# A fused attention, token-mixing and channel-mixing kernel: channel stage written out, two staging buffers, four output buffers

### What does this kernel compute?

```python
# attention: B, H, S, D = 2, 8, 768, 64
scores = q @ k.T / sqrt(D) + bias(slope of the head, distance)
keep = (key < n_global) | (0 <= rel) & (rel < n_local)          # 8 and 96
a = softmax(where(keep, scores, -1e9)); attn = a @ v
# first block: x is attn as (2, 768, 512)
h = relu(x @ w_in)                                              # 512 -> 1024
u, v = h[..., :512], h[..., 512:]
v_n = (v - mean(v)) / sqrt(var(v) + 1e-6)
x = (u * (w_spatial @ v_n + b_spatial[:, None])) @ w_out        # 768 x 768, 512 -> 512
# second block
u = x + (x.T @ U @ V).T                                         # rank 32 over the 768 tokens
out = u + relu(u @ w_ch1) @ w_ch2                               # 512 -> 2048 -> 512
```

### What does the change do?

The channel stage is written out instead of looped, and its first transposes and its first `hidden` stand inside the tail of the second batch; the second batch's `expand` calls stand between the first `hidden` and `down` calls, and the copy of tokens into `ust` is gone. Tiles 0 to 5 use two staging buffers for queries and keys in turn, with semaphores of their own; in the mixing part the three units of a round are placed differently among the other work on PE, ACT and DVE. There are four output buffers, and each of the first three output banks is signalled on its own. The loads of the second-half weights wait for the second batch's gate and projection instead of for its tokens.

```diff
+        turned_at = place[0]
...
+        qk_odd = sb("qk_odd", [P, 2, NP, SPAN, TURN])
...
-        qk_early = sb("qk_early", [P, 2, NP, SPAN, TURN])
+        qk_even = sb("qk_even", [P, 2, NP, SPAN, TURN])
...
-        ys = sb("ys", [P, 2, DM])
+        ys = [sb(f"ys{j}", [P, DM]) for j in range(2)]
...
-        place[0] = second_half_at
+        place[0] = turned_at
         uT = hi_lo("uT", [P, CM, TB * P])
         hT = hi_lo("hT", [P, 2, TB * P])
-        ust = sb("ust", [P, TB, DM])
+        ys += [sb(f"ys{j}", [P, DM]) for j in range(2, TB)]
+        assert place[0] <= gv_at
+        place[0] = gv_at
         w1.append(hi_lo("w1b", [P, CM, CHUNK]))
-        w2.append(hi_lo("w2b", [P, HF, DM]))
-        assert place[0] <= second_half_end, place[0] - second_half_end
+        w2b_hi = sb("w2b_hi", [P, HF, DM], F32R)
+        assert place[0] <= second_half_end
+        place[0] = second_half_at
+        w2.append([w2b_hi, sb("w2b_lo", [P, HF, DM], F32R)])
+        assert place[0] <= turned_at
...
-        def h_ps(t, wide):
-            return ps[:, (6 if wide else 2) + t % 2, :]
+        def h_ps(t):
+            return ps[:, 2 + t % 2, :]
 
         def uT_ps(j):
-            return ps[:, 6 + j % 2, :]
+            return ps[:, 2 + j % 2, :]
+
+        def h1_ps(f):
+            return ps[:, (4, 7)[f % 2], :]
 
         def y_ps(j):
-            return ps[:, 2 + j, :]
+            return ps[:, (0, 1, 5, 6)[j], :]
...
+            return qk_late if tile >= NT else qk_odd if tile % 2 else qk_even
+
+        def qk_signal(tile):
+            return "_loaded1" if tile < NT and tile % 2 else "_loaded0"
+
+        def qk_count(tile):
+            return 64 * sum(qk_signal(t) == qk_signal(tile) for t in range(tile + 1))
...
-                if tile:
-                    wait(sp, "qk_turned", tile)
+                if tile >= 2:
+                    wait(sp, "qk_turned", tile if tile >= NT else tile - 1)
...
-            with sp.Fori(0, NB) as tb:
-                for j in range(TB):
-                    wait(sp, "y_ready", tb * TB + j + 1)
-                    sp.dma_start(out_d[bass.ds(tb * TB + j, 1), :, :].rearrange("a p n -> (a p) n"),
-                                 ys[:, j % 2, :]).then_inc(s[f"stored{j % 2}"], 16)
-            for a in range(2):
-
-                sp.wait_ge(s[f"stored{a}"], 16 * (B * NT // 2 + 1))
+            for m in range(B * NT):
+                wait(sp, "y_ready", m + 1)
+                sp.dma_start(out_d[m, :, :], ys[m % TB][:, :]).then_inc(s[f"stored{m % TB}"], 16)
+            for j in range(TB):
+                sp.wait_ge(s[f"stored{j}"], 16 * NB)
...
-            pool.wait_ge(s["qk_loaded"], 128)
+            pool.wait_ge(s["q_loaded0"], 64)
...
-            wait(pool, "u_ready", B * NT)
-            for n in range(middle, len(chunks)):
+            wait(pool, "gate", B * NT)
+            for n in range(middle, ready["ch1", 1]):
                 split_chunk(n)
-            with pool.Fori(1, NB) as tb:
-                wait(pool, "u_transposed", tb * TB)
-                for j in range(TB):
-                    pool.tensor_copy(ust[:, j, :], tokens[:, bass.ds(tb * TB + j, 1), :].rearrange(
-                        "p a n -> p (a n)")).then_inc(s["u_staged"], 1)
+            pool.wait_ge(s["x2_sum"], B * NT)
+            for n in range(ready["ch1", 1], len(chunks)):
+                split_chunk(n)
...
-                dve.wait_ge(s["qk_loaded"], (tile + 1) * 128)
                 for a, out in enumerate((queries, k_turned[:, :, i, 0:P])):
+                    dve.wait_ge(s["qk"[a] + qk_signal(tile)], qk_count(tile))
...
+            def y_out(m):
+                j = m % TB
+                if j < TB - 1:
+                    dve.wait_ge(s["y_done"], m // TB * (TB - 1) + j + 1)
+                else:
+                    wait(dve, "h2", (m // TB + 1) * NF)
+                if m >= TB:
+                    dve.wait_ge(s[f"stored{j}"], 16 * (m // TB))
+                dve.tensor_tensor(ys[j][:, :], y_ps(j), tokens[:, m, :], ALU.add).then_inc(s["y_ready"], 1)
+
+            def finish():
                 products(1)
-
-            def uT_lo(tb):
-                for j in range(TB):
-                    dve.wait_ge(s["uT_hi"], tb * TB + j + 1)
-                    dve.tensor_tensor(uT[1][:, :, j * P:(j + 1) * P], uT_ps(j).rearrange("p (c n) -> p c n", c=CM),
-                                      uT[0][:, :, j * P:(j + 1) * P], ALU.subtract).then_inc(s["uT_lo"], 1)
-
-            def channels():
-                uT_lo(0)
-                with dve.Fori(0, NB) as tb:
-                    for f in range(NF):
-                        n = tb * NF + f
-                        dve.wait_ge(s["hT_hi"], n + 1)
-                        dve.scalar_tensor_tensor(hT[1][:, f % 2, :], ps[:, f % 2, :], 0.0, hT[0][:, f % 2, :],
-                                                 ALU.max, ALU.subtract).then_inc(s["hT_lo"], 1)
-                    with dve.If(tb < NB - 1):
-                        uT_lo(tb + 1)
-                    for j in range(TB):
-                        m = tb * TB + j
-                        wait(dve, "h2", (tb + 1) * NF)
-
-                        dve.wait_ge(s[f"stored{j % 2}"], 16 * (tb * (TB // 2) + j // 2) + 16)
-                        dve.tensor_tensor(ys[:, j % 2, :], y_ps(j), tokens[:, bass.ds(m, 1), :].rearrange(
-                            "p a n -> p (a n)"), ALU.add).then_inc(s["y_ready"], 1)
+                for j in range(2):
+                    uT_lo(0, j)
+                x2_lo(1, NT - 1, True)
+                for j in range(2, TB):
+                    uT_lo(0, j)
+                hT_lo(0)
+                mix_lo(1, True)
+                for n in range(1, NB * NF):
+                    hT_lo(n)
+                    if n <= NT // 2:
+                        add_low_rank(1, 2 * n - 2)
+                        add_low_rank(1, 2 * n - 1)
+                    tb = (n + 1) // NF
+                    if n % NF == NF - 1:
+                        if tb < NB:
+                            for j in range(TB):
+                                uT_lo(tb, j)
+                        for j in range(TB):
+                            y_out((tb - 1) * TB + j)
...
                     mix_tokens(0, t, False)
-                    if t:
-                        low_rank(0, t - 1, False)
                     unit(a)
                     gate_transpose(0, t)
                     unit(a + 1)
-                    if a + 2 <= LAST:
-                        unit(a + 2)
+                    if t:
+                        low_rank(0, t - 1, False)
                     wsp_transpose(after, (t + 1) % NT, 0, False)
                     project(0, t, False)
                     wsp_transpose(after, (t + 1) % NT, 1, False)
+                    if a + 2 <= LAST:
+                        unit(a + 2)
...
-            def hidden(tb, f):
-
-                n = tb * NF + f
+
+            def hidden(n):
+
+                f = n % NF
                 half, at = f // HF, f % HF * P
+                if f == 0:
+                    wait(pe, "uT_lo", (n // NF + 1) * TB)
                 pe.wait_ge(s["chunk_split"], ready["ch1", half])
                 wait(pe, "hT_lo", n - 1)
                 for c in range(CM):
-                    ins = product([ps[:, f % 2, :]], [w[:, c, at:at + P] for w in w1[half]],
+                    ins = product([h1_ps(n)], [w[:, c, at:at + P] for w in w1[half]],
                                   [[w[:, c, :] for w in uT]], c == 0, c == CM - 1)
                 ins.then_inc(s["h1_ps"], 1)
 
-            def down(tb, f):
-
-                wait(pe, "hT_lo", tb * NF + f + 1)
+            def down(n):
+
+                tb, f = n // NF, n % NF
+                wait(pe, "hT_lo", n + 1)
                 half, at = f // HF, f % HF
                 pe.wait_ge(s["chunk_split"], ready["ch1", half] + 1 + at // 2)
                 for j in range(TB):
-                    if f == 0:
-                        wait(pe, "y_ready", tb * TB + j - 3)
-                    ins = product([y_ps(j)], [w[:, f % 2, j * P:(j + 1) * P] for w in hT],
+                    if f == 0 and tb:
+                        wait(pe, "y_ready", (tb - 1) * TB + j + 1)
+                    ins = product([y_ps(j)], [w[:, n % 2, j * P:(j + 1) * P] for w in hT],
                                   [[w[:, at, :] for w in w2[half]]], f == 0, f == NF - 1)
+                    if f == NF - 1 and j < TB - 1:
+                        ins.then_inc(s["y_done"], 1)
                 ins.then_inc(s["h2"], 1)
 
-            def u_transpose(tb, j, source):
+            def u_transpose(tb, j):
                 n = tb * TB + j
+                wait(pe, "u_ready", n + 1)
                 wait(pe, "uT_lo", n - 1)
                 for c in range(CM):
-                    ins = transpose(uT_ps(j)[:, c * P:(c + 1) * P], source[:, j, c * P:(c + 1) * P])
+                    ins = transpose(uT_ps(j)[:, c * P:(c + 1) * P], tokens[:, n, c * P:(c + 1) * P])
```

(120 more changed lines are left out.)

67 lines of the change are left out of this document (35 added, 32 removed).

### What did one profiled run look like?

One profiled execution on the slowest core, in us unless ns is written; L12 is line 12 of the kernel. 1 busy time (PEld: TensorE's weight loads), 2 busy tenths in 40 slices (PEclk: granted clock), 3 DMA queues, 4 the chain that ended last, 5 costly groups with the idle time before them and its releaser, 6 DMA issues.

```text
span 593.3 us, 7741 instructions
## 1 busy us (share of the span) xinstructions
PE 539.8 (91%) x2724; PEld 418.6 (71%) x2724; DVE 234.6 (40%) x656; ACT 173.2 (29%) x426; POOL 116.1 (20%) x142
## 2 busy tenths in 40 slices
PE   1668999789999999999968999999999999999994
PEld 0345666557777788788737888887888887888883
DVE  5658888864765436633241110114101114011112
ACT  2565666544555432323221110112101112011100
POOL 4884000000000001598029910001000000000000
PEclk9979999998999999999967999999999999999998
DMA  6985444643523000155003300001000001000002
GB/s 168 229 187 123 95 97 116 122 99 90 122 61 99 28 28 0 33 171 153 34 0 111 102 1 1 0 0 71 0 0 0 0 0 71 0 0 0 0 0 76
DMA packets 43970, 36.91 MB, mean 62 GB/s; under 512 B 25600, under 2 KB 37888, under 8 KB 43936
## 3 DMA queue, kind: packets, MB, share of 16 engines
q1 hardware_dynamic: 37920, 20.13, 15.7%
q0 software_dynamic: 3216, 11.63, 6.4%
q10 hardware_dynamic: 2800, 4.72, 2.8%
HBM read 33.33 MB, written 3.15 MB: 61 GB/s over the span
## 4 chain that ended last, share of the span: by engine, by line
PE 79%; DVE 8%; DMA 3%; issue 3%; ACT 3%; SPq 2%; POOL 0%; DVEq 0%; ACTq 0%; POOLq 0%
PE ps L1108 65%; PE ps L1100 6%; PE ps L1148 3%; PE ps L1123 3%; DMA qk_early<-in_k 3%; SPq L318 2%; DVE k_turned L784 1%; DVE q_turned L784 1%; PE ps L1240 1%; ACT pr L535 1%; DVE pr L848 1%; DVE sc L832 1%; DVE tokens L966 1%; PE ps L1250 1%; DVE gv_lo L916 1%
## 5 line engine op out<-in xcount | busy, mean ns | idle before, releaser
L1071 DVE SCALAR_TENSOR_TENSOR hT_lo<-ps,hT_hi 128x512 fp32r<-128x512 f32 x48 | 33.2, 691 | 210.0 <-ACT hT_hi L712 210.0
L712 ACT ACTIVATE hT_hi<-ps 128x512 fp32r<-128x512 f32 x48 | 28.7, 598 | 226.7 <-PE ps L1108 226.7
L535 ACT ACTIVATE pr<-sc,small 128x256 f32<-128x256 f32 (+1 forms) x96 | 46.3, 483 | 52.4 <-DVE small L832 51.2
L1123 PE MATMUL ps<-k_turned,q_turned 64*128 64x256 f32 (+1 forms) x192 | 36.0, 455 | 22.2 <-DVE small L832 11.3
L832 DVE CUSTOM_DVE_ANT_0 sc<-ps,bias 128x256 f32<-128x256 f32 (+1 forms) x96 | 35.1, 400 | 22.3 <-PE ps L1123 19.3
L1108 PE MATMUL ps<-win_hi,xT_hi 128*128 128x512 f32 x96 | 40.2, 418 | 0.0
L1108 PE MATMUL ps<-uT_hi,w1a_hi 128*128 128x512 f32 x96 | 38.6, 402 | 1.5 <-DVE uT_lo L1062 1.5
L1123 PEld LDWEIGHTS ps<-k_turned,q_turned 64*128 64x128 f32 x192 | 16.4, 208 | 31.7 <-DVE k_turned L784 10.8
L1108 PE MATMUL ps<-uT_hi,w1a_lo 128*128 128x512 f32 x96 | 38.3, 399 | 0.0
L1108 PE MATMUL ps<-uT_lo,w1a_hi 128*128 128x512 f32 x96 | 38.3, 399 | 0.0
L1108 PE MATMUL ps<-win_hi,xT_lo 128*128 128x512 f32 x96 | 37.7, 393 | 0.0
(11 more groups left out here) (145 smaller groups left out, 1067.0 us busy)
## 6 DMA issues: line engine op xcount, KB each, us to landing
w_raw<-in_moe_w_ch POOLq DMA_DIRECT2D x16, 512.0 KB, 4.2
wsp<-in_moe_w_spatial ACTq DMA_DIRECT2D x12, 384.0 KB, 3.4
vn<-in_v SPq DMA_DIRECT2D x12, 256.0 KB, 3.6
out<-ys SPq DMA_DIRECT2D x12, 256.0 KB, 2.1
qk_early<-in_q SPq DMA_DIRECT2D x24, 112.0 KB, 3.9
qk_early<-in_k SPq DMA_DIRECT2D x24, 112.0 KB, 4.8
qk_late<-in_q SPq DMA_DIRECT2D x24, 112.0 KB, 3.4
qk_late<-in_k SPq DMA_DIRECT2D x24, 112.0 KB, 3.8
```

The source lines that it names most:

```text
L535: act.activation(pr[:, k % 3, e, 0:w], sc[:, k % 2, e, 0:w], ACT.Exp, bias=nmax[:, k % 2, e:e + 1], scale=-1.0, accum_out=sums[:, k % 3, e ...
L712: act.activation(hT[0][:, f % 2, :], ps[:, f % 2, :], ACT.Relu).then_inc(s["hT_hi"], 1)
L1071: dve.scalar_tensor_tensor(hT[1][:, f % 2, :], ps[:, f % 2, :], 0.0, hT[0][:, f % 2, :], ALU.max, ALU.subtract).then_inc(s["hT_lo"], 1)
L1123: pe.matmul(scores_ps(e)[:, 0:w], q_turned[rows, tile % 2, p, :], keys[:, window_at(i):window_at(i) + w]).then_inc(s["scores"], 1)
```

### How fast was the old version?

| what | value |
|---|---|
| time, median of 3 runs | 594.17 us (593.26 to 596.46) |
| the profiled execution: time | 595.06 us |
| the profiled execution: span | 593.3 us |
| mean granted clock of PE | 0.973 |
| PE busy | 539.8 us, 91% of the span |
| DVE, ACT, POOL busy | 234.6, 173.2, 116.1 us |
| chain that ended last | PE 79%, DVE 8%, DMA 3%, issue 3%, ACT 3% |

### What was expected?

The prediction took PE to bound the kernel where the change acts. Tail 11.5, end 3.5, head 4 and mixing rounds 3 us sum to 22 us, from 594 to 572 us, range 564 to 580 us.

### What happened to the run time?

Run time went down by 4.0%.

| kernel | median | runs | ratio to the kernel before, 95% interval |
|---|---|---|---|
| before | 594.16 us | 593.26 to 596.46 | |
| after | 570.75 us | 568.82 to 572.91 | 0.9601 [0.9552, 0.965] |

The account below looks back on a forecast made before the run.

Parts of the forecast that it names:

- The tail: Second batch's tail, 290 to 318 us: first `hidden` and expansion inside it cut PE's waits and half clock; 11.5 us gained.
- The end: Last output tiles: with four buffers and a signal for each bank the last addition starts about 3.5 us earlier.
- The head: First loads: second staging buffer lets them run on, filling DMA holes behind tile 0 and near 44 us; about 4 us.
- The mixing rounds: Mixing part: placing the units apart removes idle time and slow clock on PE; perhaps 3 us over all rounds.
- The written-out rounds: Channel stage's rounds without loops: they change nothing on PE, the order at the border of two rounds being the same.
- the rival that the prediction named for that case: Long written-out code starves PE of instructions, losing 22 us and more, for about 600 us; chance of slower 0.02.

### Why was the prediction right, and which of its terms were not?

The main cause of the gain: the second batch's tail no longer holds up the channel stage. With that tail alone put back in line the kernel took 582.5 us instead of 570.8, 11.8 us more, half of the whole 23.4 us; from the last projection's end to the first hidden slice it was 15.4 us before, 3.1 us after and 15.5 us with the tail back in line.

- **The tail, 11.5 us forecast.** Right in size and in mechanism. From the second batch's first product to the last matmul the kernel took 373.9 us before and 361.7 us after, 12.2 us less (363.1 us in a second profile, 10.9 less). The estimate took PE's busy time at full clock, 13.8 us, out of the stretch from 290 to 318 us and left 3 us of waiting; that makes 11.2 us, of which it counted 11.5. The trace after shows one wait of 2.27 us and one of 0.6 us. Of the 12 us, at least about 4 are the half clock: the kernel before, with needless matmuls put into the tail's waits, kept its clock at 1.00 there and became 4.0 us faster, with no step of the chain taken away. That PE "need not fall to half clock" held only in part: of nine profiles with the new tail as it stands in the kernel after, five show the clock near 0.5 for some 3 us behind the wait of 2.27 us. The Trainium skill, page "TensorE: Matmul & The Clock Gate", part 1, says that PE's clock is set by how busy PE has recently been, at 1.2 or 2.4 GHz; with that the trace agrees: in the tail of before the granted clock stood at 1.00 until 301 us and then fell to 0.50 (1.2 GHz), behind PE's waits, and with the waits filled it stayed at 1.00.
- **The end, 3.5 us forecast.** The forecast was that with four buffers and a signal for each output bank the last addition no longer waits for the first stores. Right: 9.2 us from the last matmul to the end before, 5.1 us after, and 8.7 us with the old end put back into the new kernel, a difference of 3.6 us. The buffers are the larger part (8.1 us with two buffers but the signals kept, 6.4 us with four buffers and one signal), since the third addition must otherwise wait for a store.
- **The head, 4 us forecast.** Too large, and in part for another reason than the one given. The forecast was that the second staging buffer lets the loads run on and so fills two holes in the work of the DMA engines, at 9 to 12 us behind tile 0 and near 44 us. The first hole did fill, but with the loads ahead taken out it is filled as well: the loads of the first weights now wait only for the queries and are issued at 7.0 us instead of 9.0 us. The second hole is shorter but still there with and without them. The first mixing product started on average at 120.8 us over nine profiles with the loads ahead, 122.5 us over two without them and 123.3 us over three with the whole head of before: 2.5 us, uncertain by about 1 us. At an earlier mark that scatters less, the first product of `u_v`, it is 3.0 us (41.8 us before, 38.8 us after on average), and of these the loads ahead bring 0.1 us (38.9 us without them). So the step that failed here is the one that gave the gain to the second staging buffer; what the loads ahead bring behind that mark, 1.5 us by the averages, is within the scatter. The forecast took two holes of the DMA engines as if each were worth its length to PE. The single pair of profiles (122.4 against 119.0 us) would have seemed to confirm 3.4 us; the same kernel profiled again started at 122.2 us.
- **The mixing rounds, 3 us forecast.** The step that was mis-sized: the rounds took 87.8 us before and 81.0 us after, 6.8 us, and 87.8 us again with their order put back. The forecast took one stretch, 2.3 us idle and a clock of 0.83, and gave "perhaps 3 us over all rounds". That stretch, the first round, alone was worth 3.6 us, idle time and half clock added, and the other five rounds 0.4 to 1.1 us each, with a wait of 0.58 us for ACT's copy of the probabilities in four of them, which the one stretch that the forecast read could not show. The first round's part hangs on one turn of queries and keys on DVE: with only that put back ahead of the gate's split the rounds took 84.5 us.
- **The written-out rounds, nothing forecast.** Right: written out alone, the kernel before took 595.6 us, ratio 1.0017 [1.0, 1.0034]. It neither gained nor starved PE of instructions, so the rival that the prediction named for that case (about 600 us) fell.

The sum of 22 us met the measured 23.4 us in part because a term that was 1.5 us too large and one that was almost 4 us too small stood side by side; that part of the agreement is luck. The times with one part undone (11.8, 7.5, 4.6 and one to three us) add up to 25 to 27 us, more than 23.4, and by the ratios to the kernel before measured beside each to about 29 us; the medians of after itself lie 0.9 us apart in two sets, and each part's undoing can also bring a slow stretch of clock, so the parts are known to a microsecond or two, not better. Not tested alone were the later loads of the second-half weights, the dropped copy of tokens and the other choice of banks.

### What carries over to other kernels?

Where two stages meet, take the busy time at full clock out of the stretch between them: the rest, waits and half clock together, is what an overlap can give (14 us here, of which 12 were gained). Find the first product of the next stage whose operands are ready and put it in front of the last small steps of the stage before; with the first transposes moved still earlier, this kernel fell from 571.7 to 563.8 us. Before an effect of a few microseconds is believed, split several profiles of the same kernel at the same marks: here one stretch scattered by 3 us with nothing changed.

### What did the runs show of the hardware?

The clock's answer to a wait is not the same each time. Two profiles of the kernel after show the same pattern ahead of the first hidden slice, PE busy 0.83 and 0.86 of 3 us behind a stretch of 3.6 of 4 us. In one the granted clock stayed at 1.00; in the other it was 0.51 in the following 3 us. Seven more profiles, of kernels that differ from this one only elsewhere (the head's loads, the order of the mixing rounds, the end), have the same wait of 2.27 us at this place. Of all nine, the clock fell for some 3 us in five and stayed at 1.00 in four. What it costs can be read from the same nine: from the second batch's first product to the last matmul the five take 362.6 to 363.1 us and the four 361.0 to 361.7 us, so about 1.6 us. The same kernel had another slow stretch between 118 and 124 us (0.75) in the second profile and none in the first, and the two spans are 566.9 and 571.8 us. A part of the 4 us of scatter of this kernel's times (568.82 to 572.91 us, mean clocks from 0.998 to 0.988) is therefore the clock; its runs do not line up with the mean clock strictly (569.44 us came with 0.992, 572.06 us with 0.994). What decides between the two was not found.
